# Chunk 0 of a gated delta rule solved by 16x16 diagonal inverses and three rounds of products

## What was changed

Chunk 0's solve alone is altered. Of each 64x64 system the four 16x16 diagonal blocks are inverted, with beta as the starting diagonal, so that the inverse comes out scaled by beta. The values are multiplied by these inverses ("spread"), the strictly lower rest of the system is multiplied by them ("mix"), and three rounds (R01, R02, V0, and R11, R12, V1 for the second step) each multiply the last result by the mix and add the spread values. Chunk 1's key transposes and Gram products come right after chunk 0's Gram products, chunk 1's keys are scaled on GpSimd, and chunk 0's scores and crosses stand elsewhere in the order. The core of the diff; the functions before it in each engine are as above.

```diff
 
 FRONT = ("T0", "T1", "S0", "S1")
 AHEAD = ("KS0",)
-FIRST = ("Q0", "P0", "K1", "T1", "Q1", "P1", "X1", "T0", ("M1", 0), ("M1", 1), ("F1", 0), "V0", ("F1", 1), "KS1",
-         "V1", "YT0")
+FIRST = ("T1", "T0", "Q0", "K1", ("U0", 0, 1, 2), "R01", "P0", "R02", "Q1", "V0", "KS1", ("U1", 0, 1, 2), "R11", "X1",
+         "R12", "P1", "V1", "YT0")
...
+        def copy_links(s):
+            act.wait_ge(blk_set, blocks_until(0))
+            for o in range(2):
+                copy(links[s][:, o::2, :], gram_bank(s, o)[:, :].rearrange("p (a t) -> p a t", t=C)).then_inc(links_copied, 1)
+        def take_spread(s):
+            for turn in (0, 2):
+                n = cid(0, f"U{s}", turn)
+                act.wait_ge(filled, n + 1)
+                copy(solo[:, turn // 2, :, :], place(n)[:, 0:PAIRS * D].rearrange("p (a e) -> p a e", e=D)).then_inc(taken[slot(n)], 1)
...
         def first():
+            take_transposes(1, "T1", keys_of(1, 1))
+            take_transposes(1, "T0", keys_of(1, 0))
+            for s in (1, 0):
+                for h in range(2):
+                    move_blocks(1, s, h)
+            take_upper(1, 1)
+            take_upper(1, 0)
             take_transposes(0, "Q0", qT)
+            take_scores("K1", key_cross)
+            take_spread(0)
+            take_mix(0, 0)
             take_scores("P0", pT)
-            take_scores("K1", key_cross)
-            take_transposes(1, "T1", knT[:, fill_of(1, 1)])
+            high_weights(0)
             take_transposes(0, "Q1", qT)
-            for h in range(2):
-                move_blocks(1, 1, h)
-            take_upper(1, 1)
+            for half in range(2):
+                take_mix(1, half)
+            take_spread(1)
+            take_scores("X1", query_cross)
             take_scores("P1", late_pT)
-            take_scores("X1", query_cross)
-            take_transposes(1, "T0", knT[:, fill_of(1, 0)])
-            for h in range(2):
-                move_blocks(1, 0, h)
-            for n in range(2):
-                high_weights(n)
-            fill_first_diagonal(0, 1)
-            fill_first_diagonal(0, 0)
-            take_outer(0, 0)
-            fill_first_diagonal(1, 1)
-            fill_first_diagonal(1, 0)
-            take_outer(0, 1)
+            high_weights(1)
             square(2)
-            act.wait_ge(filled, cid(0, "V0", 1) + 1)
-            act.wait_ge(blk_set, blocks_until(1))
-            take_upper(1, 0)
             high_weights(2)
...
         def first_solve():
             dve.wait_ge(blk_set, 2)
             dve.wait_ge(inv_clean, 2)
-            nc.vector.tensor_tensor(blk[:, :, :], blk[:, :, :],
-                                    beta_blk[:, :].unsqueeze(1).to_broadcast([P, BLK, BLK]), ALU.mult).then_inc(first_step, 1)
-            for j in range(BLK - 1):
-                shape = [P, BLK - 1 - j, j + 1]
-                prod = flat(delta[:, :, :])[:, 0:shape[1] * shape[2]].rearrange("p (i c) -> p i c", c=j + 1)
+            low, out = corners(blk), corners(inv)
+            nc.vector.tensor_tensor(low, low, beta_blk[:, :].rearrange("p (b i) -> p b i", b=2).unsqueeze(3).to_broadcast([P, 2, SUB, SUB]),
+                                    ALU.mult).then_inc(first_step, 1)
+            for j in range(SUB - 1):
+                shape = [P, 2, SUB - 1 - j, j + 1]
+                prod = flat(delta[:, :, :])[:, 0:2 * shape[2] * shape[3]].rearrange("p (b i c) -> p b i c", b=2, c=j + 1)
                 dve.wait_ge(first_step, 2 * j + 1)
-                nc.vector.tensor_tensor(prod, blk[:, j + 1:BLK, j:j + 1].to_broadcast(shape),
-                                        inv[:, j:j + 1, 0:j + 1].to_broadcast(shape), ALU.mult).then_inc(first_step, 1)
+                nc.vector.tensor_tensor(prod, low[:, :, j + 1:SUB, j:j + 1].to_broadcast(shape),
+                                        out[:, :, j:j + 1, 0:j + 1].to_broadcast(shape), ALU.mult).then_inc(first_step, 1)
                 dve.wait_ge(first_step, 2 * j + 2)
-                nc.vector.tensor_tensor(inv[:, j + 1:BLK, 0:j + 1], inv[:, j + 1:BLK, 0:j + 1], prod,
-                                        ALU.subtract).then_inc(inv_ready if j == BLK - 2 else first_step, 1)
+                nc.vector.tensor_tensor(out[:, :, j + 1:SUB, 0:j + 1], out[:, :, j + 1:SUB, 0:j + 1], prod,
+                                        ALU.subtract).then_inc(inv_ready if j == SUB - 2 else first_step, 1)
...
+        def take_round(s, r, job, dst):
+            for turn in range(3):
+                await_taken(dve, cid(0, f"U{s}", turn))
+            for o in range(2):
+                n = cid(0, job, o)
+                dve.wait_ge(filled, n + 1)
+                nc.vector.tensor_tensor(dst[:, o::2, :], place(n)[:, 0:PAIRS * D].rearrange("p (a e) -> p a e", e=D),
+                                        part_after(s, r % 2, o), ALU.add).then_inc(taken[slot(n)], 1)
...
         def first():
-            turn_solved(0)
-            scale_inverse(0)
             turn_inverse(0)
             take_diagonal(1)
-            take_inner(0, 0)
-            take_inner(0, 1)
+            take_odd(0)
+            take_mix(0, 1)
+            take_round(0, 1, "R01", delta)
+            take_round(0, 2, "R02", res_v)
+            take_round(0, 3, "V0", delta_0)
+            take_rest(0, 1, "KS1")
             dve.wait_ge(consts_set, 3)
-            take_delta(0, 0, "V0")
             mask_scores("P0", pT)
-            take_rest(0, 1, "KS1")
+            take_odd(1)
+            take_round(1, 1, "R11", delta)
+            take_round(1, 2, "R12", res_1)
             mask_scores("P1", late_pT)
-            take_delta(0, 1, "V1")
+            take_round(1, 3, "V1", delta)
...
+        def spread(s):
+            pe.wait_ge(invT_set, 1)
+            if s:
+                await_pair(pe, cid(0, "KS1"))
+            else:
+                await_values(pe, 0, 0)
+            for turn in range(3):
+                await_room(pe, cid(0, f"U{s}", turn))
+            for a in range(PAIRS):
+                for turn in range(3):
+                    o = min(turn, 1)
+                    for h in range(2):
+                        for b in range(2):
+                            rows, at = slice(C * h + BLK * b, C * h + BLK * b + BLK), C * (h ^ (turn == 2)) + BLK * b
+                            last = mm(place(cid(0, f"U{s}", turn))[at:at + BLK, a * D:a * D + D], invT[rows, s * U + 2 * a + o, :],
+                                      values_of(0, s)[0][rows, 2 * a + o, :], start=True, stop=True)
+                    if a == PAIRS - 1:
+                        last.then_inc(filled, 1)
+        def make_mix(s):
+            pe.wait_ge(invT_set, 1)
+            pe.wait_ge(links_set, s + 1)
+            if s:
+                pe.wait_ge(mix_taken, 4)
+            else:
+                pe.wait_ge(blk_set, blocks_until(1))
+                pe.wait_ge(upper_set, 2)
+            for turned in range(2):
+                for a in range(PAIRS):
+                    for o in range(turned, 2):
+                        for b in range(2):
+                            for h in range(2):
+                                rows, at = slice(C * h + BLK * b, C * h + BLK * b + BLK), key_half(h, turned)
+                                col = BLK * (a if turned else 2 * a + o)
+                                last = mm(mix_bank(b, turned)[at, col:col + BLK], links[s][rows, 2 * a + o, :],
+                                          invT[rows, s * U + 2 * a + o, :], start=True, stop=True)
+                            if a == PAIRS - 1 and o == 1:
+                                last.then_inc(mix_filled, 1)
+        def follow(s, r, job, before_job, left):
+            if r == 1:
+                for turn in range(2):
+                    await_taken(pe, cid(0, before_job, turn))
+                pe.wait_ge(mix_taken, 4 * s + 4)
+            else:
+                await_pair(pe, cid(0, before_job))
+            n = cid(0, job)
+            await_room(pe, n)
+            await_room(pe, n + 1)
+            for a in range(PAIRS):
+                for o in range(2):
+                    for h in range(2):
+                        at, to = (key_half(h, o), key_half(h, 0)) if r == 2 else (key_half(h, 0), key_half(h, o))
+                        unit = U + a if r == 2 and o else 2 * a + o
+                        right = part_after(s, 0, o)[at, a, :] if r == 1 else left[at, 2 * a + o, :]
+                        last = mm(place(n + o)[to, a * D:a * D + D], mix[s][at, unit, :], right, start=True, stop=True)
+                    if a == PAIRS - 1:
+                        last.then_inc(filled, 1)
         def first():
+            keys_transposed(1, 1)
+            keys_transposed(1, 0)
+            early_gram(1, 1)
+            early_gram(1, 0)
             pe.wait_ge(q_loaded, 32)
             transposes(0, "Q0", qn)
+            cross("K1", other_keys)
+            spread(0)
+            make_mix(0)
+            follow(0, 1, "R01", "U0", None)
```

(105 more changed lines are left out.)

76 lines of the change are left out of this document (46 added, 30 removed).

## The program it belongs to

```python
def _attn_ref(q, k, v, beta):            # q, k, v: 4 x 8 x 768 x 48; beta: 4 x 8 x 768
    k_n = k / (np.linalg.norm(k, axis=-1, keepdims=True) + 1e-06)
    state = np.zeros((B, H, D, D), dtype=np.float32)
    for t in range(S):
        kt, vt, bt = (k_n[:, :, t], v[:, :, t], beta[:, :, t, None])
        y[:, :, t] = np.einsum('bhd,bhde->bhe', q[:, :, t], state)
        v_old = np.einsum('bhde,bhd->bhe', state, kt)
        state = state + bt[:, :, :, None] * np.einsum('bhd,bhe->bhde', kt, vt - v_old)
    return y
# y, brought to tokens (3072 x 384), then goes through two dense layers with w_in (384 x 2048), w_out (2048 x 384):
#   first:  h = x @ w_in; g = maximum(h, 0) + log1p(exp(-abs(h))); x = g @ w_out
#   second: h = x @ w_in; g = h * cos(h); x = g @ w_out
```

## The kernel as it stood

| | before |
|---|---|
| median of 3 runs | 997.2 us |
| span of the profiled execution | 994.6 us |
| TensorE busy / VectorE / ScalarE / GpSimd | 953.7 / 734.0 / 517.8 / 333.1 us |
| granted TensorE clock from 10 to 20 us | 1.00 |
| ... from 20 to 35, 35 to 50, 50 to 65, 65 to 80 us | 0.66, 0.68, 0.50, 0.79 |
| TensorE busy in those stretches | 8.75, 4.93, 11.77, 12.22 us of 15 |
| from 100 to 150 us: clock, TensorE busy | 1.00, 47.58 us of 50 |

### Profiler output for the unedited kernel

One profiled execution on the slowest core, in us unless ns is written; L12 is line 12 of the kernel. 1 busy time (PEld: TensorE's weight loads), 2 busy tenths in 40 slices (PEclk: granted clock), 3 DMA queues, 4 the chain that ended last, 5 costly groups with the idle time before them and its releaser, 6 DMA issues.

```text
span 994.6 us, 23444 instructions
## 1 busy us (share of the span) xinstructions
PE 953.7 (96%) x9960; PEld 794.5 (80%) x9960; DVE 734.0 (74%) x1132; ACT 517.8 (52%) x854; POOL 333.1 (33%) x417
## 2 busy tenths in 40 slices
PE   3579999999999999999999999999999999999998
PEld 3578878888888888888788888888888888888897
DVE  5977886778687777856746668768778778687775
ACT  5664744563655456444645545545555455554543
POOL 2089748804940791296002793100101001001000
PEclk9669999999999999999999999999999999999999
DMA  9314113102200310111006311000102001010011
GB/s 213 64 36 95 33 51 66 49 17 46 64 9 19 66 49 2 24 29 48 17 4 222 96 32 64 1 1 24 41 1 65 1 11 54 0 31 3 1 33 32
DMA packets 110679, 42.50 MB, mean 43 GB/s; under 512 B 89040, under 2 KB 105936, under 8 KB 110576
## 3 DMA queue, kind: packets, MB, share of 16 engines
q1 hardware_dynamic: 105984, 39.73, 16.1%
q10 hardware_dynamic: 4592, 1.28, 0.7%
HBM read 31.56 MB, written 9.44 MB: 41 GB/s over the span
## 4 chain that ended last, share of the span: by engine, by line
PE 80%; DVE 10%; POOL 5%; issue 2%; ACT 1%; DMA 1%; ACTq 0%; DVEq 0%; POOLq 0%
PE quad L1865 15%; PE bank L1843 8%; PE bank L1844 8%; PE bank L1845 8%; PE quad L1872 8%; PE bank L1865 7%; PE quad L1843 4%; PE quad L1845 4%; PE quad L1844 4%; PE bank L1872 3%; POOL inv L566 3%; DVE blk L1037 2%; POOL blk L563 2%; PE quad L1863 1%; DVE inv L1138 1%
## 5 line engine op out<-in xcount | busy, mean ns | idle before, releaser
L1364 DVE TENSOR_TENSOR g_lo<-tmp,g_hi 128x512 fp32r<-128x512 f32 x192 | 155.4, 810 | 6.6
L1843 PE MATMUL bank<-x_hi,wi_hi 128*128 128x512 f32 x372 | 146.6, 394 | 1.3 <-issue 1.3
L1844 PE MATMUL bank<-x_lo,wi_hi 128*128 128x512 f32 x372 | 145.0, 390 | 0.0
L1845 PE MATMUL bank<-x_hi,wi_lo 128*128 128x512 f32 x372 | 145.0, 390 | 0.0
L1865 PE MATMUL quad<-g_hi,wo_hi 128*128 128x512 f32 x368 | 143.6, 390 | 0.0
L1865 PE MATMUL quad<-g_hi,wo_lo 128*128 128x512 f32 x368 | 143.4, 390 | 0.0
L566 POOL TENSOR_TENSOR inv<-inv,blk 128x31 f32<-128x31 f32 (+15 forms) x155 | 120.2, 776 | 12.1
L1872 PE MATMUL quad<-g_lo,wo_hi 128*128 128x512 f32 x368 | 117.3, 389 | 0.0
L603 POOL TENSOR_TENSOR x_lo<-x_raw,x_hi 128x1536 fp32r<-128x1536 f32 x6 | 23.2, 3859 | 269.2 <-ACT x_hi L635 269.2
L1362 DVE CAST g_hi<-tmp 128x512 fp32r<-128x512 f32 x192 | 98.0, 511 | 20.2 <-PE quad L1872 0.5
L929 ACT ACTIVATE tmp<-bank,consts 128x512 f32<-128x512 f32 x72 | 49.7, 690 | 119.0 <-PE bank L1845 119.0
(11 more groups left out here) (220 smaller groups left out, 1940.5 us busy)
## 6 DMA issues: line engine op xcount, KB each, us to landing
stage<-in_moe_w_in SPq DMA_DIRECT2D x32, 192.0 KB, 3.2
stage<-in_moe_w_out SPq DMA_DIRECT2D x8, 768.0 KB, 5.1
qn<-in_q SPq DMA_DIRECT2D x24, 192.0 KB
x_t<-x_res SPq DMA_DIRECT2D x6, 768.0 KB, 3.4
x_raw<-x_t SPq DMA_DIRECT2D x6, 768.0 KB, 5.0
res_v<-in_v SPq DMA_DIRECT2D x22, 192.0 KB, 3.7
out_x<-res SPq DMA_DIRECT2D x160, 24.0 KB, 1.5
kn<-in_k SPq DMA_DIRECT2D x32, 96.0 KB, 3.1
```

The source lines that it names most:

```text
L1364: nc.vector.tensor_tensor(lo, g, hi.bitcast(FP32), ALU.subtract).then_inc(g_ready, 1)
L1843: mm(dst, wi_hi[:, ft, kt, :], hi[:, kt, :], start=(kt == 0), stop=False)
L1844: mm(dst, wi_hi[:, ft, kt, :], lo[:, kt, :], start=False, stop=False)
L1845: last = mm(dst, wi_lo[:, ft, kt, :], hi[:, kt, :], start=False, stop=(kt == KT - 1))
```

## Expected

TensorE was taken to set the pace from its first dense product, so only that start and later waits on chunk 1's inverse could move: 997.2 - 0.5 - 1.7 = 995.0 us, range 989.5 to 1001.5.

## On the chip

New time over old: 1.0131, so slower.

The changed kernel takes 1010.1 us (median of 4 runs, 1009.91 to 1011.55) against 997.0 us before: ratio 1.0131, 95% interval 1.0119 to 1.0143. It is 13 us slower; 995.0 us was predicted, and the range ended at 1001.5.

What follows compares the result with a forecast made beforehand.

Steps and rivals of the forecast that it cites:

- The solve: VectorE's solve of chunk 0: 30 operations in 8.8 us in place of 23.4, inverse ready some 16 us earlier, near 31 us.
- chunk 1's key scaling: Moved to GpSimd; with a half-size scaling it was to give about 1.5 us more ahead of chunk 0's inverse.
- The products behind the inverse: TensorE between chunk 0's inverse and first dense product: about 1,600 instructions, 26 us at full clock, 50 us at half.
- a fifth at the half clock: A fifth of the instructions behind the inverse, gaps between rounds included, would run at half clock, adding 5 us.
- The other side: Alternating rounds keep TensorE at half clock until a start at 82 us or later; about 1003 us; slower overall had 0.23.
- the late start of the first spread: Before TensorE's first spread: ScalarE's queue was to delay it to about 35 us, after an inverse near 31 us.
- the tail: Last transposes and splits ahead of the first dense product: expected to expose another 4 us.
- Waits between rounds: Copies and adds between chunk 0's rounds on TensorE: expected to expose some 4 us.
- Chunk 1's inverse: GpSimd's inverse of chunk 1 would come some 18 us earlier, giving back 1.7 of TensorE's 2.4 us idle (100 to 150 us).

## Afterwards

### Why the prediction was wrong

**The main cause.** The kernel became 13 us slower (1010.1 against 997.0 us) because behind chunk 0's inverse TensorE now has 1,620 pairs of weight load and matmul to run, where it had 524, and a long run of such small pairs gets its instructions no faster than 128 pairs in 3.5 to 4.0 us, about 30 ns a pair. The stretch from the inverse to the first dense product grew from 27.9 to 54.4 us, and that product came at 91.6 in place of 74.5 us. Over the whole kernel the instruction queue moved seven more blocks of 16 KB (86 against 79), one for each 128 of the 896 new pairs. TensorE stood in gaps of up to 1.92 us, most of them in the middle of a group of products and with nothing to wait for. Eight such gaps, 11.4 us in all, each ended 2.2 to 2.7 us after the next block had started to arrive. With half of the pairs of the spread (values times inverses) and of the mix (the rest of the system times inverses) left out, 384 pairs or three blocks, the kernel took 999.6 in place of 1010.1 us and the first dense product came 11.9 us earlier, 31 ns a pair; with the same pairs left out but their columns kept it took 1001.7; with all pairs and half of the columns 1012.3. So nearly all of it goes by the count, and little by the columns. The Trainium skill (Runtime: NRT & Kernel Launch, Instruction fetch mechanics) says that each engine's instructions are refilled by DMA in blocks of 16 KiB, 256 instructions, and that crossing a block is mostly hidden. By that rule the blocks' size agrees with this trace, and the hiding does not: the gaps were up to 1.92 us. The trace splits the round of one block: its transfer starts 1.1 to 1.8 us after TensorE has resumed, and TensorE resumes 2.2 to 2.7 us after that start. What sets these two times was not tested.

**Work moved behind the inverse.** Of the 1,096 pairs more in that stretch, 200 are not new. They are chunk 0's scores, its query cross and query transposes, which had run while VectorE solved. At 30 ns a pair they are worth up to 6 us, an estimate from the pace above; those that fill a wait between rounds cost less. TensorE stood idle for 5.6 us ahead of the first spread, where some of them could have run. No run moved them back, so their share of the 13 us is not shown.

**The solve: right mechanism, half of the gain.** The forecast was 8.8 us for the 30 operations of VectorE's new solve, and the inverse at 31 us. The operations took 12.7 us, of which 4.1 us are two that GpSimd held up; without these 8.6 us, so the fit from the old rows was good. A third hold-up of 2.5 us lay ahead of them, in the copy of the starting diagonal, beside chunk 1's key scaling, which I had counted as pure gain when moved to GpSimd. The inverse was ready at 37.2 us, 9.3 us earlier than before in place of 16. With no GpSimd work beside the solve it was ready at 32.4 us, and the kernel took 1006.5 us, 3.6 us less. The Trainium skill (SBUF — State Buffer, SBUF: two separate sides) describes a port pair shared by VectorE and GpSimd as a lock held for a whole instruction, taken by VectorE operations with two SBUF inputs or in a two-port mode. By that rule the two operations with two inputs in SBUF are held up, and the trace agrees: each ended within 0.1 us of the GpSimd operation that had started before it, the longer one after 2.30 us in place of 0.24. The copy has one input and ended in the same way; whether it ran in a two-port mode no run shows.

**The products behind the inverse: the step that failed.** I counted about 1,600 pairs, which was right (1,620), and priced them at 16 ns each at the full clock, 26 us, with a fifth at the half clock, 31 us in all. All but the last dozen took 49 us, from 39.2 to 88.2, waits between the rounds included. The 16 ns came from one group of 128 at 16.7 us, when TensorE had run only 16 other matmuls since standing idle for 7.4 us. A group of 128 is exactly one block: it shows what TensorE can issue from instructions that it holds already, not what can be kept up, and the sum had no term for the supply of instructions. At 30 ns a pair 1,600 pairs take 48 us. The fifth at the half clock was off too: the granted clock from 39.2 to 91.6 us was 0.74 on the mean, about half of that time at the half level. That cost little by itself, as the mix pairs show under "The other side". So of the 17.6 us by which the first dense product came later than forecast (91.6 against 74), 14 lie in this stretch (49 us against 31 and 4 for the waits) and 4.2 in the late start of the first spread (39.2 against 35), less 0.6 us by which the tail was shorter.

**Waits between rounds.** I allowed 4 us of copies and adds and 4 us for the tail. Between the inverse and the last small product such waits came to 2.3 us (1.3 us for the first step's deltas, 0.7 us at a copy, 0.3 us at an add), perhaps 3.0 with a gap of 0.73 us ahead of the first round, and the tail from 88.2 to 91.6 us took 3.4 us. These terms were about right, if a little high.

**Chunk 1's inverse.** I expected GpSimd to finish it 18 us earlier, and 1.7 us of TensorE's later idle time back. It came 23.5 us earlier (85.3 against 108.7 us), and TensorE's idle time between 100 and 200 us fell from 2.4 to 0.8 us. That is 1.6 us back, as forecast. Another 1.6 us came back unforeseen: the first dense products, 18 matmuls, ran at the full clock and took 4.3 us, where before they began at the half clock and took 5.9.

**The other side.** I named the half clock, a start at 82 us or later and 1003 us as the way to be slower. The direction came true and not the reason. In the run with half of the columns the clock was at its half level from 35 to 80 us, against 0.64, 0.79 and 0.66 with the whole change, and the first dense product came at 91.9 instead of 91.6 us. In the run with one more wait per product, all columns kept, 127 mix pairs took 3.63 us at the half clock in place of 2.06 at the full one, and the next pairs started at 47.72 in place of 47.69 us, because the gap behind them was gone. The half clock costs nothing where the pairs cannot come faster anyway. Nor is it a price for every pair: 128 spread pairs at the half clock took 1.98 us, 15 ns each, and then TensorE stood for 1.47 us.

**Gram products moved up.** Chunk 1's Gram products ended at 30.6 us. Query transposes and the key cross followed them, and then TensorE stood idle for 5.6 us ahead of the first spread, so the Gram products did not delay it. No run undid this part alone.

### What to carry to other kernels

Where a stretch consists of many small matmuls, count the instructions as well as the columns, and take the price of one from a stretch longer than 128 pairs: a short group after an idle time ran here at twice the rate that could be kept up (16 against 30 ns a pair). A rewrite that trades a serial chain on one engine for hundreds of small matmuls can lose by it, as here 9 us gained against 896 new pairs, some 27 us at 30 ns each; merging them into fewer and wider ones is what the runs suggest (8.4 us back for 384 pairs fewer with the same columns, in a kernel that no longer computes the same). Work that fills an engine's idle time, as the scores did, should stay there when the order is changed. And work given to an idle GpSimd is not free while VectorE runs a chain of short operations on SBUF: here it held up three of them, and keeping it away gave 3.6 us back.

### What the runs showed of the hardware

- Small pairs of weight load and matmul, mix products: 127 in 2.06 us at the full clock, then a gap of 1.92 us; 127 in 3.63 us at the half clock with a gap of 0.07. Spread products: 128 in 1.98 us at the half clock, then a gap of 1.47 us.
- The instruction queue's blocks of 16 KB: one for 128 pairs (seven more for 896 pairs, three fewer for 384); the gaps ended 2.2 to 2.7 us after a block had started, and the blocks themselves took about 1.2 us.
- After 5.6 us of idle time TensorE ran 192 pairs before the first gap, which end with the first spread (gap until 43.72 us). With half of the spread and mix pairs left out it ran 191, which reach to the end of the first mix (gap until 43.40 us).
- A satisfied semaphore wait that is a TensorE instruction of its own cost about 107 ns (96 of them stretched a group from 2.87 to 13.17 us, both at the half clock); one wait that rides on the matmul cost nothing that could be measured (1010.9 against 1010.1 us).
- VectorE operations of 0.20 to 0.24 us took 2.24 to 2.72 us when a GpSimd operation of 2.4 to 2.8 us had started before them.
